# Value sums kept with features on partitions: GpSimd adds and scales the halves in place of TensorE's fold products

## The diff under test

The value sums stay with features on partitions. A transfer (`lower`) brings the lower 64 partitions of a head's sums beside the upper ones; GpSimd adds both and multiplies by the inverse sums, which have gone to device memory and come back as one row spread over 64 partitions (`store_inverse`, `spread_inverse`). This is done for head h-2 while head h runs. x then comes from memory in the layout that the second layer needs, so the fold products, VectorE's scaling and the turns of x go. TensorE's filler transposes ahead of the first head become 25, 20 and 14 in place of 20 and 10, and two of the four parts of the second layer's first product run ahead of the last value sums.

```diff
+            def store_inverse(h):
+
+                sp.wait_ge(norm_step, 2 * h + 2)
+                sp.dma_start(inv_rows[h, :].rearrange("(p t) -> p t", t=NT), inv_sum[:, h % 2, :]).then_inc(inv_stored, 16)
+
+            def lower(h):
+
+                sp.wait_ge(o_saved, 2 * h + 2)
+                if h >= 1:
+                    sp.wait_ge(added, h)
+                sp.dma_start(o_low[:, :], o_sb[D:P, h % 2, :, :].rearrange("d c n -> d (c n)"))\
+                    .then_inc(lowered[h % 2], 16)
+
+            def spread_inverse(h):
+
+                at = h % 2 * D
+                if h >= 2:
+                    sp.wait_ge(scaled, h - 1)
+                sp.wait_ge(inv_stored, 16 * h + 16)
+                sp.dma_start(inv_across[at:at + D, :], inv_rows[h:h + 1, :].to_broadcast([D, S]))\
+                    .then_inc(inv_spread[h % 2], 16)
...
                 if h + 1 < NH:
                     place_bits(h + 1)
+                if h >= 4 and h % 2 == 0:
+                    store_pair((h - 4) // 2)
+                if h >= 2:
+                    lower(h - 2)
+                if h >= 1:
+                    store_inverse(h - 1)
                 if h + 1 < NH:
                     load_w_in(h + 1)
                 load_w_out(h)
                 if h + 2 < NH:
                     sp.wait_ge(v_ready, h + 1)
                     load_v(h + 2)
-                if h >= 2 and h % 2 == 0:
-                    store_pair(h // 2 - 1)
+                if h >= 1:
+                    spread_inverse(h - 1)
...
+            def finish(h):
+
+                at = h % 2 * D
+                pool.wait_ge(lowered[h % 2], 16 * (h // 2) + 16)
+                pool.wait_ge(o_saved, 2 * h + 2)
+                if h % 2 == 0 and h >= 2:
+
+                    pool.wait_ge(pairs_stored, 16 * (h // 2))
+                sums = o_sb[0:D, h % 2, :, :].rearrange("d c n -> d (c n)")
+                nc.gpsimd.tensor_tensor(x_pair[at:at + D, :], sums, o_low[:, :], ALU.add).then_inc(added, 1)
+                pool.wait_ge(added, h + 1)
+                pool.wait_ge(inv_spread[h % 2], 16 * (h // 2) + 16)
+                rows = x_pair[at:at + D, :].rearrange("d (t p) -> d t p", p=P)
+                inv = inv_across[at:at + D, :].rearrange("d (p t) -> d t p", t=NT)
+                nc.gpsimd.tensor_tensor(rows, rows, inv, ALU.mult).then_inc(scaled, 1)
...
             for h in range(1, NH):
                 if h + 1 < NH:
                     qk(h + 1)
+                v_parts(h)
                 share_of_w_in(h)
-                v_parts(h)
-            pool.wait_ge(w_step, 2 * NH)
+                if h >= 2:
+                    pool.wait_ge(w_step, 2 * h + 2)
+                    finish(h - 2)
+                    pool.wait_ge(scaled, h - 1)
             pool.sem_inc(w_in_split, 1)
+            finish(NH - 2)
+            pool.wait_ge(scaled, NH - 1)
+            finish(NH - 1)
...
-                    if t == 2 and h >= 1:
-                        result(h - 1, 0)
-                    if t == 4 and h >= 1:
-                        result(h - 1, 1)
...
-            keep_busy(20)
+            keep_busy(25)
             pe.wait_ge(hash_ready, 1)
             hash_bits(0)
-            keep_busy(10)
+            keep_busy(20)
             scores(0)
             scores(1)
+            keep_busy(14)
...
-                    if t == 2 and h >= 1:
-                        fold_half(h - 1, 0)
-                    if t == 4 and h >= 1:
-                        fold_half(h - 1, 1)
...
-                    if g == NT * NH - 2:
-                        x_transpose(0, 0)
-                        x_transpose(0, 1)
-            x_transpose(0, 2)
-            x_transpose(0, 3)
-            for part in range(3):
-                values(NH - 1, 1, part)
-            for c in range(2):
-                fold_half(NH - 1, c)
...
-            hidden(0)
+            hidden(0, range(0, 2))
+            for part in range(3):
+                values(NH - 1, 1, part)
+            hidden(0, range(2, KD))
...
-                if c < NC - 1 and KF // 2 <= ft < KF // 2 + KD:
-                    x_transpose(c + 1, ft - KF // 2)
```

More of the change, by code:

```diff
@@ L6, in attention_relu2_top1_kernel @@
 def attention_relu2_top1_kernel(nc, batch, q, keys, v, proj, w_in, w_out, s_in, b_in, w_gate, w_ogate, w1, w2, out,
-                                x_pairs, x2_rows):
+                                x_pairs, x2_rows, inv_rows):
     f32 = mybir.dt.float32
@@ L88, in attention_relu2_top1_kernel @@
         ident = put("ident", [P, P])
-        fold = put("fold", [P, P])
         ones = put("ones", [P, P], bf16)
@@ L173, in attention_relu2_top1_kernel @@
         swap = probs[:, 1, :]
-        o_sb = put("o_sb", [P, 2, HALF])
-        x_pair = put("x_pair", [P, NT, 2 * D])
+        o_sb = put("o_sb", [P, 2, 2, HALF])
         bits_sb = put("bits_sb", [P, HALF])
@@ L195, in attention_relu2_top1_kernel @@
         sum_eps = put("sum_eps", [P, NT])
-        inv_sum = put("inv_sum", [P, NT])
+        inv_sum = put("inv_sum", [P, 2, NT])
+        x_pair = put("x_pair", [P, S])
+        o_low = put("o_low", [D, S])
+        guard = put("guard", [P, 1])
+        inv_across = put("inv_across", [P, S])
         attention_end = cursor[0]
@@ L278, in attention_relu2_top1_kernel @@
         o_saved = sem("o_saved")
-        folded = sem("folded")
+        inv_stored = sem("inv_stored")
+        inv_spread = [sem(f"inv_spread{j}") for j in range(2)]
+        lowered = [sem(f"lowered{j}") for j in range(2)]
+        added = sem("added")
+        scaled = sem("scaled")
         norm_step = sem("norm_step")
-        result_done = sem("result_done")
         pairs_stored = sem("pairs_stored")
@@ L290, in attention_relu2_top1_kernel @@
         x_loaded = sem("x_loaded")
-        x_ready = sem("x_ready")
         x_hi_done = sem("x_hi_done")
@@ L484, in store_pair @@
             def store_pair(i):
-                sp.wait_ge(result_done, 4 * i + 4)
-                sp.dma_start(x_pairs[i, :, :], x_pair[:, :, :].rearrange("p t d -> p (t d)"))\
+                sp.wait_ge(scaled, 2 * i + 2)
+                sp.dma_start(x_pairs[i, :, :], x_pair[:, :])\
                     .then_inc(pairs_stored, 16)
+            def store_inverse(h):
[14 more added lines that the diff above has]
+                    .then_inc(inv_spread[h % 2], 16)
             def load_x(c):
@@ L536, in _ @@
                     load_x(0)
+            store_pair(PAIRS - 2)
+            lower(NH - 2)
+            store_inverse(NH - 1)
+            spread_inverse(NH - 1)
+            lower(NH - 1)
             store_pair(PAIRS - 1)
@@ L574, in _ @@
                 if c < NC - 1:
-                    sp.wait_ge(x_ready, KD * (c + 1))
+                    sp.wait_ge(x_lo_done, KD * (c + 1))
                     load_x(c + 1)
@@ L678, in constants @@
                                     allow_small_or_imprecise_dtypes=True))
[L679 to L684, removed]
                 pool.wait_ge(pool_step, steps[0])
@@ L715, in _ @@
                 pool.wait_ge(x2_stored[j], 16 * (NC - 1))
-            pool.wait_ge(x_ready, KD * NC)
+            pool.wait_ge(x_lo_done, KD * NC)
             pool.wait_ge(slots_ready, 1)
@@ L768, in chain @@
                 dve.wait_ge(dve_step, done[0])
+            nc.vector.memset(guard[:, :], 1e-9)
             nc.vector.memset(hash_sb[:, :, :], 0.0)
@@ L846, in invert_sums @@
                 dve.wait_ge(exp_done, NT * h + NT)
-                nc.vector.tensor_scalar(sum_eps[:, :], row_sum[:, h % 2, :], 1e-9, None, ALU.add).then_inc(norm_step, 1)
+                if h >= 2:
+                    dve.wait_ge(inv_stored, 16 * h - 16)
+                nc.vector.tensor_tensor(sum_eps[:, :], row_sum[:, h % 2, :], guard[:, :].to_broadcast([P, NT]), ALU.add)\
+                    .then_inc(norm_step, 1)
                 dve.wait_ge(norm_step, 2 * h + 1)
[L849 to L862, removed]
+                nc.vector.reciprocal(inv_sum[:, h % 2, :], sum_eps[:, :]).then_inc(norm_step, 1)
             def x_split(c, kd):
                 m = KD * c + kd
-                bank = kd if c == 0 else 2
                 dve.wait_ge(x_hi_done, m + 1)
-                nc.vector.tensor_tensor(x_parts[:, c % 2, 1, kd, :], ps[:, bank, :],
+                nc.vector.tensor_tensor(x_parts[:, c % 2, 1, kd, :], x_raw[:, kd, :, :].rearrange("p t c -> p (t c)"),
                                         x_parts[:, c % 2, 0, kd, :].bitcast(f32), ALU.subtract).then_inc(x_lo_done, 1)
@@ L893, in _ @@
             invert_sums(NH - 1)
-            result(NH - 1, 0)
-            result(NH - 1, 1)
             dve.wait_ge(small_loaded, 64)
@@ L1245, in save_half @@
                 act.wait_ge(pv_done, hh + 1)
-                if hh >= 2:
-                    act.wait_ge(folded, hh - 1)
-                nc.scalar.activation(o_sb[:, c, :], ps[:, 6, 0:HALF], ACT.Copy).then_inc(o_saved, 1)
+                if hh >= 4:
```

(44 more changed lines are left out.)

## The program it belongs to

```python
scores = scale * np.matmul(q, k.transpose(0, 1, 3, 2))
scores = np.where(mask, scores, -1000000000.0)
scores = scores - np.max(scores, axis=-1, keepdims=True)
attn = np.exp(scores)
attn = attn / (np.sum(attn, axis=-1, keepdims=True) + 1e-09)
attn_out = np.matmul(attn, v)
...
x = np.ascontiguousarray(attn_out.transpose(0, 2, 1, 3)).reshape(B * S, H * D)
h = x @ w_in
r = np.maximum(h, 0.0)
x2 = (s * (r * r) + b) @ w_out
```

## Where the time went without the edit

| what | value |
|---|---|
| median of 3 runs | 743.68 us (742.99 to 743.88) |
| profiled execution, its own time / its span | 743.64 us / 741.9 us |
| mean granted TensorE clock | 0.992 of full speed |
| TensorE matmul busy | 721.9 us (97%) |
| VectorE / ScalarE / GpSimd busy | 459.3 / 341.0 / 129.8 us |
| attention, up to the first product of the second layer | 266.5 us |
| one head (hash product at 29.84 us to the next at 45.35 us) | 15.51 us |
| chain of waits: fold products (L1583) | 2.8% of the span |

### One profiled run, no edit

One profiled execution on the slowest core, in us unless ns is written; L12 is line 12 of the kernel. 1 busy time (PEld: TensorE's weight loads), 2 busy tenths in 40 slices (PEclk: granted clock), 3 DMA queues, 4 the chain that ended last, 5 costly groups with the idle time before them and its releaser, 6 DMA issues.

```text
span 741.9 us, 11794 instructions
## 1 busy us (share of the span) xinstructions
PE 721.9 (97%) x3922; PEld 621.6 (84%) x3923; DVE 459.3 (62%) x1021; ACT 341.0 (46%) x665; POOL 129.8 (17%) x161
## 2 busy tenths in 40 slices
PE   7899999999999989999999999999999999999995
PEld 6799999999999878888888888888888888888884
DVE  7999999999999854444543434347757722222271
ACT  5887878878788733333312222222465211111150
POOL 4344333443333100000000000000001121211111
PEclk9999999999999999999999999999999999999998
DMA  7455454554544220000300001005062610101010
GB/s 175 117 152 150 133 137 133 155 146 133 141 111 123 97 79 1 1 0 1 114 0 1 1 0 57 1 1 224 18 250 79 254 58 29 58 29 57 29 58 4
DMA packets 36641, 61.37 MB, mean 83 GB/s; under 512 B 6031, under 2 KB 18015, under 8 KB 36576
## 3 DMA queue, kind: packets, MB, share of 16 engines
q1 hardware_dynamic: 33936, 52.80, 24.4%
q0 software_dynamic: 2400, 7.34, 3.0%
q10 hardware_dynamic: 240, 0.39, 0.2%
HBM read 38.18 MB, written 9.96 MB: 65 GB/s over the span
## 4 chain that ended last, share of the span: by engine, by line
PE 91%; DVE 4%; ACT 1%; DMA 1%; SPq 1%; issue 1%; ACTq 0%; POOL 0%; DVEq 0%; POOLq 0%
PE ps L1499 55%; PE ps L1554 9%; PE ps L1569 8%; PE ps L1541 4%; PE ps L1542 4%; PE ps L1583 3%; PE ps L1519 2%; PE ps L1786 2%; PE ps L1703 1%; DVE neg_max L825 1%; PE ps L1757 1%; DVE pt_lo L840 1%; PE ps L1689 1%; DMA kq_lo<-kq_hi 1%; PE ps L1725 1%
## 5 line engine op out<-in xcount | busy, mean ns | idle before, releaser
L1499 PE MATMUL ps<-x_parts,w_in_hi 128*128 128x512 f32 x384 | 118.4, 389 | 0.0
L902 DVE TENSOR_TENSOR g_sb<-g_sb 128x512 f32<-128x512 f32 x48 | 33.2, 692 | 124.3 <-ACT g_sb L1318 124.3
L1254 ACT ACTIVATE probs<-ps,row_bias,row_scale 128x768 f32<-128x768 f32 x96 | 95.3, 993 | 20.4 <-DVE row_bias L831 20.3
L1266 ACT ACTIVATE pt_hi<-ps 128x384 fp32r<-128x384 f32 x192 | 84.4, 491 | 30.4 <-PE ps L1554 28.7
L840 DVE TENSOR_TENSOR pt_lo<-ps,pt_hi 128x384 fp32r<-128x384 f32 x192 | 97.1, 547 | 0.8 <-ACT pt_hi L1266 0.8
L825 DVE TENSOR_REDUCE neg_max<-ps 128x1 f32<-128x768 f32 x96 | 91.5, 953 | 8.3 <-PE ps L1542 7.9
L1318 ACT ACTIVATE g_sb<-ps 128x512 f32<-128x512 f32 x48 | 28.7, 598 | 142.6 <-PE ps L1499 142.6
L1554 PE MATMUL ps<-ident,probs 128*128 128x128 f32 x576 | 83.2, 279 | 2.7 <-DVE pt_lo L840 2.7
L1499 PEld LDWEIGHTS ps<-x_parts,w_in_hi 128*128 128x128 f32 x384 | 72.0, 188 | 14.9
L1554 PEld LDWEIGHTS ps<-ident,probs 128*128 128x128 f32 x576 | 64.3, 140 | 21.2 <-issue 15.1
L1499 PE MATMUL ps<-w_out_hi,g_hi 128*128 128x512 f32 x192 | 77.1, 402 | 1.5 <-DVE g_lo L910 1.5
(11 more groups left out here) (222 smaller groups left out, 1240.6 us busy)
## 6 DMA issues: line engine op xcount, KB each, us to landing
w_in_raw<-in_moe_w_in SPq DMA_DIRECT2D x16, 256.0 KB, 3.1
w_out_raw<-in_moe_w_out SPq DMA_DIRECT2D x16, 256.0 KB, 3.2
early_w<-in_moe_w SPq DMA_DIRECT2D x8, 512.0 KB, 7.3
second_w<-in_moe_w SPq DMA_DIRECT2D x8, 512.0 KB, 6.1
w_raw<-in_moe_w SPq DMA_DIRECT2D x4, 1024.0 KB, 8.5
kq_raw<-in_q SPq DMA_DIRECT2D x16, 192.0 KB, 3.9
v_nat<-in_v SPq DMA_DIRECT2D x16, 192.0 KB, 3.4
x_pairs<-x_pair SPq DMA_DIRECT2D x8, 384.0 KB, 2.4
```

Source lines behind the costliest of these rows:

```text
L902: nc.vector.tensor_tensor(g_sb[:, m, :], g_sb[:, m, :], g_sb[:, m, :], ALU.mult).then_inc(g_step, 1)
L1254: nc.scalar.activation(probs[:, m, :].rearrange("p (c n) -> p c n", c=2), banks(2 * m, 2), ACT.Exp, bias=row_bias[:, m:m + 1], scale=row_s ...
L1266: nc.scalar.activation(pt_hi[:, c, a * HT:(a + 1) * HT, x * P:(x + 1) * P], ps[:, 4 + a, 0:HALF].rearrange("p (k n) -> p k n", n=P), ACT.C ...
L1499: ins = nc.tensor.matmul(out, stationary[a], moving[b], start=first and (a, b) == passes[0], stop=last and (a, b) == passes[-1])
```

## On the chip

Change in run time: +6.3%.

The changed kernel takes 791.25 us (median of 4 runs, 790.28 to 792.45) against 743.78 us before: ratio 1.0627, 95% interval 1.0613 to 1.0641. It is 47 us slower; forecast were 738 us and a range of 723 to 751.

What follows compares the result with a forecast made beforehand. A once-a-head loop through GpSimd, 16.0 us a round against TensorE's 15.5, was to bound about twelve heads: 743.7 less 9 outside it, less 2 for the first three heads, plus 6 lost, about 738 us, range 723 to 751.

Steps and rivals of the forecast that it cites:

- The loop: Once a head through GpSimd, the next head's hash, its bits and the lowering transfer: 16.0 us a round against 15.5.
- add, multiply, cast, subtraction: GpSimd's part of a round: add and multiply 3.7 us, the next head's cast 0.83 and subtraction 1.84, signals 0.2.
- end of subtraction to the first placing: Part of a round before SyncE places bits: hash 1.05 us, bits 0.66, signals 0.2.
- five placings, and a pair's store every second head, up to the lowering's issue: SyncE's part of a round: four issues 3.6 us, the lowering one issue (0.75) later, 0.4 on average for stores.
- lowering transfer to the next add: Last part of a round: 2.8 us, booked for the fifth transfer and its landing, with the lowering one issue later.
- The twelve heads were to lose 6 us: Heads running in the loop at 16.0 us each against 15.5: 6 us lost.
- The strongest way to a slower end: GpSimd's strided multiply or the transfer costs 1 us more: twelve heads lose 12 us more, time 750 us.
- The way to a faster end: GpSimd's work on 64 partitions is quicker than on 128: the loop stays under the pace, time about 725 us.
- The 2 us that the first three heads were to win: The first three heads of the attention go faster: 2 us won.
- The 9 us won behind the loop: Outside the loop: twelve groups of turns of x fall away, 5.5 us, and the last two folds with waits, 3.5.
- The gain of a head: TensorE's fold products in the attention, priced by weight loads: 1.5 us a head, about 24 us for sixteen heads.

## Looking back

### Why the prediction was wrong

**The main cause.** The changed kernel is 47 us slower because SyncE issues the lowering transfer of an older head behind the five transfers that place the next head's bits, while GpSimd finishes that older head before it splits the q and k of a further one. This closes a loop through GpSimd, SyncE and the transfers once a head, and one round of it, from one add of GpSimd to the next, takes 19.8 us, where a head took 15.5. Issuing the lowering transfer and the store of a pair of heads ahead of the q copies, the three transfers that copy q's parts to where scores and bits read them, with every instruction and byte kept, brought the time from 791.25 back to 744.54 us. A second add on GpSimd cost 23.3 us in the changed kernel, and nothing that shows once the loop was open.

**The loop was foreseen; its round was summed too short.** The prediction had this loop with 16.0 us a round. Measured over the changed kernel's twelve rounds, by part:

| part of a round | forecast us | measured us |
|---|---|---|
| add, multiply, cast, subtraction | 6.6 | 6.9 |
| end of subtraction to the first placing | 1.9 | 5.1 |
| five placings, and a pair's store every second head, up to the lowering's issue | 4.7 | 4.2 |
| lowering transfer to the next add | 2.8 | 3.6 |
| sum | 16.0 | 19.8 |

**The step that failed** is the second line. The prediction let the placing wait for the hash product and its bits alone, 1.9 us. The code of the placing waits for the q copies as well: three transfers that start at the same end of the subtraction as the hash; the last is issued 1.2 us later and takes 3.3 to 4.7 us more to land. In each of the twelve rounds they landed after the bits were ready. Of two things that a step waits for, the sum took the one that was on the chain in the kernel before. There the copies were issued 2.2 to 5.6 us ahead of the hash product, and had landed before the bits were ready in all heads but one, though in every second of the later heads by less than 0.8 us. With GpSimd's split late, they start late too. Leaving out the copies of fourteen heads brought a round from 19.8 to 17.7 us. It did not bring 16.0, because in that kernel hash and bits take 2.7 us and not 1.9, the multiply takes 2.26 us and not 1.84, and the lowering transfer 3.9 us to the add and not 2.8. The twelve heads were to lose 6 us by this sum and lost 47.3: that is 41 of the 53 us by which the forecast missed.

**The strongest way to a slower end** was said to be a multiply slowed by its stride or a slower transfer, 1 us a head, and 750 us. Both are longer than booked, by 0.4 and 0.8 us a round; they are the smaller part of the error, beside the 3.2 us of the copies. The multiply reads its scales with a step of 24 bytes and takes 23% longer than the add (2258 against 1835 ns); that the step is the reason wasn't tested. The Trainium skill, page GPSIMD Engine Reference, section Performance pitfalls for Q7 kernels, states a cost per element about half higher for a kernel that reads SBUF with a step of over 8 bytes; here one operand of two is read so, and the rise is the smaller one of 23%. The way to a faster end, less time for GpSimd's work on 64 partitions, fell: its add there takes 1835 ns, its subtraction on 128 takes 1813.

**The gains outside the loop.** The 2 us that the first three heads were to win came to 0.4 us (44.7 us up to the hash product of head 3, and 45.1 before). The 9 us won behind the loop came to nothing: from head 15's hash to the end it is 510.4 us, and was 510.3. In that stretch TensorE is busy 4.8 us less (492.8 for 497.6), and new waits eat it. The last head's add, multiply and store now run behind the attention, and ScalarE waits 7.6 us for that store before it rounds the next part of w_out; VectorE waits for that part, and TensorE behind VectorE stands idle for 3.7 us. TensorE waits 1.6 us more for the last hash's split and 1.2 us for the split of x.

**The gain of a head was sized too high.** TensorE's fold products were priced at 1.5 us a head by their weight loads. With the transfer issued behind the copies and TensorE setting the pace again, a head takes 14.7 us, and TensorE's busy time per head goes from 15.5 to 14.5 us. So the folds were worth 1.0 us a head, 12 us in these twelve heads and not 18. That kernel takes 730.95 us, 1.7% faster than before the change: the idea pays, its order of issues did not.

### What to carry to other kernels

When work moves to an engine with idle time, follow its inputs and outputs until the path meets itself: if that happens once per iteration, the round's latency bounds the iteration however idle each engine is. Sum that round from the code's waits, all of them, and not from the old chain, which shows only the wait that came last before. A queue that issues in order is part of the loop, so the place of an issue in it can be worth more than the work that was moved: here 791, 745 and 731 us for three places of the same two transfers. The place also sets which operations of GpSimd and VectorE meet, and that too has a price, as the next section shows.

### What the runs showed of the hardware

An operation of VectorE that reads both operands from SBUF can be held up by GpSimd. VectorE's subtraction for the split of x read one operand from PSUM before (684 ns, the longest 692) and reads both from SBUF now; the rows are of the changed kernel, GpSimd and then VectorE, from the timeline and from the chain of waits around 309 us:

```profile
309.34 2.57 POOL L698 TENSOR_TENSOR x_pair<-x_pair,inv_across 64x768 f32<-64x768 f32 x1
```

```profile
308.58 0.56 DVE x_parts L912
...
309.73 2.72 DVE x_parts L912
```

The one from 309.73 takes 2.72 us, and ends 0.54 us after GpSimd's multiply, which had started 0.39 us ahead of it. The small sum of 6 elements that now adds a tensor in place of a constant takes 509 ns on average, and took 162. Its median is 172 ns; seven of the sixteen take 273 to 1627 ns, and each of these ends 0.02 to 0.03 us behind a GpSimd operation that was running when it started. One of them, from two timelines of the changed kernel:

```profile
99.84 1.80 POOL L669 TENSOR_TENSOR kq_lo<-kq_raw,kq_hi 128x768 fp32r<-128x768 f32 x1
```

```profile
100.24 1.42 DVE L904 TENSOR_TENSOR sum_eps<-row_sum,guard 128x6 f32<-128x6 f32 x1
```

The Trainium skill, page SBUF — State Buffer, section Who interferes with whom, says that a VectorE instruction with two SBUF inputs contends with a GpSimd instruction that reads SBUF, that the lock on the ports they share is exclusive, and that the order of issue decides who blocks; this trace agrees (2.72 us for 0.68, 1.42 for 0.16, and the ends behind GpSimd's). With the lowering transfer and the store issued ahead of the q copies, where the kernel takes 744.54 us, that small sum met GpSimd's work in seven of the twelve heads; with both issued behind the copies, where it takes 730.95 us, in none, and it was 6.1 us shorter in all.

The granted clock of TensorE over the twelve heads fell from 1.00 to 0.94 in the changed kernel, where it waited up to 3.3 us at a time, and is 1.00 in both kernels with the transfer issued ahead of the bits; the same products kept it busy 191.2 us there and 174.5 in the faster of these. The hash products of the changed kernel that appear in its chain take 1.05 to 2.16 us: about one time to twice, as the two levels of 2.4 and 1.2 GHz are apart.

```profile
30.42 1.05 PE ps L1557 x6
...
199.95 2.16 PE ps L1557 x6
```
